# Middle blocks of a fused attention and two-layer kernel: seven-product joins through PSUM accumulation and ScalarE copies

### What is the reference?

```python
# decayed linear attention: 4 batches, 8 heads, 768 positions, head size 64
state = gamma * state + k[t] v[t]^T ;  y[t] = scale * q[t] state
x = y as [3072, 512]
# first layer (where the change acts): 512 -> 2048 -> 512
h = x @ w_in
g = where(h >= 1, h, where(h <= -1, 0, (h + 1) ** 2 / 4))
x2 = g @ w_out
# second layer: 512 -> 1024 -> 512, softmax-weighted unit, normalised
h2 = x2 @ w_in2 ; s = h2 * softmax(h2) ; out = layer_norm(s) * g_ln @ w_out2
```

### Which lines change?

Products 1, 6, 7 and 4 now accumulate in one PSUM place (`chain`), products 5 and 3 in another, product 2 in a third. ScalarE copies four partial sums of each pair into h (P1, U2 = P1 + P6, P5, and the finished h21); VectorE does three joins in a pair instead of seven additions. The order of products becomes 1, 2, 6, 5, 3, 7, 4, and the down products are issued in halves (two of the four accumulators each) between them. The gate has a tensor of its own, where it shared one with the low part of g, so the clamp waits for the low part and no longer for the down product. The splits of x move in the orders of ScalarE and VectorE, and loads of the weight sums are issued in another order.

```diff
-P_ORDER = (1, 2, 7, 6, 5, 3, 4)
+P_ORDER = (1, 2, 6, 5, 3, 7, 4)
+COPIES = ("P1", "U2", "P5", "h21")
+JOINS = ("h11", "h12", "h22")
...
-    split_in_place("g", [P, 2, BLK])
+    split("g", [P, 2, BLK])
+    plain("g_raw", [P, 2, BLK])
...
-        half_bank = [hb[n // 2][:, n % 2 * HALF:(n % 2 + 1) * HALF] for n in range(4)]
-        P_PLACE = {1: 0, 2: 1, 6: 2, 7: 3, 5: 0, 3: 1, 4: 2}
+        chain = hb[0][:, LEFT_T]
+        P_PLACE = {1: chain, 6: chain, 7: chain, 4: chain, 2: hb[1][:, LEFT_T], 5: hb[1][:, RIGHT_T],
+                   3: hb[1][:, RIGHT_T]}
+        P_OPENS = (1, 2, 5)
...
# TensorE, one product
-                                  start=k == 0 and i == 0, stop=k == 1 and i == 2)
+                                  start=p in P_OPENS and k == 0 and i == 0, stop=k == 1 and i == 2,
...
# TensorE, one pair
+                f1_before, f0, f1 = (divmod(blk * FT1 + 2 * p - n, FT1) for n in (3, 2, 1))
                 if q:
-                    pe.wait_ge(sem["taken1"], 7 * q)
+                    pe.wait_ge(sem["part1"], copied(q - 1, "h21"))
...
                 product(1, block_of(first, 0), "b11")
+                if q:
+                    pe.wait_ge(sem["taken1"], joined(q - 1, "h12"))
+                else:
+                    down(*f0, (0, 1))
+                    pe.wait_ge(sem["gmax"], SEVEN[0] * FT1)
                 have("b21")
                 product(2, block_of(first, 1), "b21")
...
+                if q:
+                    down(*f1_before, (2, 3))
+                pe.wait_ge(sem["part1"], copied(q, "P1"))
+                have("t2")
+                product(6, sums(1), "t2")
+                pe.wait_ge(sem["taken1"], joined(q, "h11"))
+                have("t1")
+                product(5, sums(2), "t1")
+                attention(blk + 1, 4 * p)
+                if q:
+                    down(*f0, (0, 1))
+                else:
+                    down(*f0, (2, 3))
+                attention(blk + 1, 4 * p + 1)
+                pe.wait_ge(sem["part1"], copied(q, "P5"))
+                have("b22")
+                product(3, sums(3), "b22")
                 have("t3")
                 product(7, sums(0), "t3")
...
                 if q:
-                    down(*divmod(blk * FT1 + 2 * p - 2, FT1))
...
+                    down(*f0, (2, 3))
+                else:
+                    down(*f1, (0, 1))
+                pe.wait_ge(sem["taken1"], joined(q, "h22"))
                 have("t4")
                 product(4, block_of(second, 1), "t4")
                 attention(blk + 1, 4 * p + 2)
-                down(*divmod(blk * FT1 + 2 * p - 1, FT1))
+                if q:
+                    down(*f1, (0, 1))
                 attention(blk + 1, 4 * p + 3)
...
# ScalarE, one pair
+                if q:
+                    square(*divmod(blk * FT1 + f - 1, FT1))
+                    copy_product(q, "P1")
+                    high(*divmod(blk * FT1 + f - 1, FT1))
                 if p == 1:
                     evacuate(blk - 1)
...
+                x_parts_now("b11", "b21")
+                copy_product(q, "U2")
+                copy_product(q, "P5")
+                x_parts_now("t2", "t1", "b12", "b22")
                 square(blk, f)
+                x_parts_now("t3")
                 high(blk, f)
+                copy_product(q, "h21")
+                x_parts_now("t4")
...
             def high(blk, f):
                 wait(act, sem["gmax"], blk * FT1 + f + 1)
+                wait(act, sem["g_used"], blk * FT1 + f - 1)
...
# VectorE, the clamp
-                wait(dve, sem["g_used"], n - 1)
+                wait(dve, sem["g_lo"], n - 1)
...
# VectorE, one pair
+                if q:
+                    dve.wait_ge(sem["part1"], copied(q - 1, "h21"))
+                    dve.wait_ge(sem["taken1"], joined(q - 1, "h22"))
+                    clamp(*divmod(blk * FT1 + f - 1, FT1))
+                    larger(*divmod(blk * FT1 + f - 1, FT1))
+                    dve.wait_ge(sem["gmax"], blk * FT1 + f - 1)
+                    join(q, "h11")
                 if p == 1:
                     evacuate(blk - 1)
...
+                x_parts_now("b11", "b21")
                 attention(blk + 1, 4 * p)
                 attention(blk + 1, 4 * p + 1)
...
+                join(q, "h12")
+                dve.wait_ge(sem["taken1"], joined(q, "h12"))
                 clamp(blk, f)
...
+                join(q, "h22")
+                x_parts_now("t2", "t1", "b12", "b22")
                 larger(blk, f)
...
+                x_parts_now("t3", "t4")
                 attention(blk + 1, 4 * p + 2)
                 attention(blk + 1, 4 * p + 3)
```

More of the change, by code:

```diff
@@ L70, in made, with copied, joined @@
     return len(P_ORDER) * q + P_ORDER.index(product) + 1
+def copied(q, name):
+    return len(COPIES) * q + COPIES.index(name) + 1
+def joined(q, name):
+    return len(JOINS) * q + JOINS.index(name) + 1
 def pair_number(blk, p):
@@ L89, in x_parts @@
     return sum(7 if n in SEVEN else KT for n in range(1, blk + 1))
-X_ORDER = (("t3", "b11", "b21", "t2", "t1", "b22", "t4"), ("b11", "b21", "t3", "t2", "t1", "b22", "t4"))
+X_ORDER = (("t3", "b11", "b21", "t2", "t1", "b22", "t4"), ("b11", "b21", "t2", "t1", "b22", "t3", "t4"))
 LAST_X = ("b11", "b21", "b12", "b22")
@@ L168, in place @@
     plain("scratch", [P, 1])
-    plain("warm", [P, BLK // 2])
     for name in STATISTICS:
@@ L198, in place @@
     plain("w_pair", [P, 2, 512])
+    mem["warm"] = put("warm", [P, BLK // 2], at=cursor[0])
     plain("h", [P, 2, BLK])
@@ L247, in first_phase @@
     x3, h, s = mem["x3"], mem["h"], mem["s"]
-    part, part7 = h[:, 0, RIGHT_T], h[:, 1, RIGHT_T]
     Y_PART = {"b11": y[:, 0:2, LEFT_T], "t1": y[:, 0:2, RIGHT_T], "b12": y[:, 0:2, RIGHT_T], "b21": y[:, 2:4, LEFT_T],
@@ L279, in first_phase @@
         acc = [bank(f"acc{m}") for m in range(KT)]
-        half_bank = [hb[n // 2][:, n % 2 * HALF:(n % 2 + 1) * HALF] for n in range(4)]
-        P_PLACE = {1: 0, 2: 1, 6: 2, 7: 3, 5: 0, 3: 1, 4: 2}
+        chain = hb[0][:, LEFT_T]
+        P_PLACE = {1: chain, 6: chain, 7: chain, 4: chain, 2: hb[1][:, LEFT_T], 5: hb[1][:, RIGHT_T],
+                   3: hb[1][:, RIGHT_T]}
+        P_OPENS = (1, 2, 5)
         def of_product(p):
-            return half_bank[P_PLACE[p]]
+            return P_PLACE[p]
+        h11, h12, h21, h22 = h[:, 0, LEFT_T], h[:, 0, RIGHT_T], h[:, 1, LEFT_T], h[:, 1, RIGHT_T]
         def gelu_in(blk, f):
@@ L436, in _ @@
                     if more:
-                        load_sum(q + 1, 0)
                         load_sum(q + 1, 1)
+                        load_sum(q + 1, 2)
                     if p == 2:
@@ L447, in _ @@
                     if more:
-                        load_sum(q + 1, 2)
                         load_sum(q + 1, 3)
+                        load_sum(q + 1, 0)
                     if p == 1:
@@ L551, in product @@
                         last = mm(of_product(p), weights(ww, k), x_part(block, xx)[:, k, :],
-                                  start=k == 0 and i == 0, stop=k == 1 and i == 2)
+                                  start=p in P_OPENS and k == 0 and i == 0, stop=k == 1 and i == 2,
+                                  skip_group_check=p not in P_OPENS)
                 last.then_inc(sem["products1"], 1)
@@ L575, in pair @@
                 product(1, block_of(first, 0), "b11")
+                if q:
[3 more added lines that the diff above has]
+                    pe.wait_ge(sem["gmax"], SEVEN[0] * FT1)
                 have("b21")
                 product(2, block_of(first, 1), "b21")
-                if q == 0:
-                    down(*divmod(blk * FT1 + 2 * p - 2, FT1))
-                    pe.wait_ge(sem["gmax"], SEVEN[0] * FT1)
+                if q:
[15 more added lines that the diff above has]
+                product(3, sums(3), "b22")
                 have("t3")
                 product(7, sums(0), "t3")
-                have("t2")
-                product(6, sums(1), "t2")
-                attention(blk + 1, 4 * p)
                 if q:
[L588 to L596, removed]
+                    down(*f0, (2, 3))
+                else:
+                    down(*f1, (0, 1))
+                pe.wait_ge(sem["taken1"], joined(q, "h22"))
                 have("t4")
@@ L605, in up @@
                 if blk > SEVEN[0] and f < 2:
-                    pe.wait_ge(sem["taken1"], 7 * LAST_Q)
+                    pe.wait_ge(sem["taken1"], joined(LAST_Q - 1, "h22"))
+                    pe.wait_ge(sem["part1"], copied(LAST_Q - 1, "h21"))
                 else:
@@ L636, in first_up, with down @@
                 last.then_inc(sem["h_ready"], 1)
-            def down(blk, f):
+            def down(blk, f, ms=range(KT)):
                 wait(pe, sem["g_lo"], blk * FT1 + f + 1)
@@ L641, in down @@
                     wait(pe, sem["w_out_lo"], f + 1)
-                for m in range(KT):
+                for m in ms:
                     if f == 0 and blk:
@@ L648, in down @@
```

(55 more changed lines are left out.)

### What does the profiler show before the change?

How to read it: one execution, slowest core, us unless ns; L and a number is a source line. 1 busy time by engine, 2 the same in 40 slices (tenths; PEclk the granted TensorE clock), 3 DMA queues, 4 the chain that set the end, 5 groups by cost and what they waited for, 6 DMA issues and landing times.

```text
span 849.3 us, 14132 instructions
## 1 busy us (share of the span) xinstructions
PE 844.6 (99%) x5396; PEld 720.6 (85%) x5396; DVE 549.5 (65%) x1020; ACT 355.6 (42%) x557; POOL 294.6 (35%) x278
## 2 busy tenths in 40 slices
PE   9999999999999999999999999999999999999998
PEld 7788888888988889889988888888888888888886
DVE  5655567756755486545854563567888888898831
ACT  2444343323322243222522232356465766775642
POOL 2688555445323242324312122236441112321000
PEclk9999999999999999999999999999999999999999
DMA  9934448764444444444353414200166654456351
GB/s 333 386 105 145 136 157 304 270 213 135 150 137 139 128 133 149 141 138 133 119 167 113 125 37 149 100 25 25 39 212 177 173 168 150 149 183 180 122 175 61
DMA packets 75588, 129.14 MB, mean 152 GB/s; under 512 B 7552, under 2 KB 25984, under 8 KB 75520
## 3 DMA queue, kind: packets, MB, share of 16 engines
q1 hardware_dynamic: 74944, 127.71, 46.5%
q10 hardware_dynamic: 576, 0.52, 0.2%
HBM read 94.65 MB, written 33.55 MB: 151 GB/s over the span
## 4 chain that ended last, share of the span: by engine, by line
PE 98%; DMA 1%; SPq 0%; ACT 0%; issue 0%
PE acc L647 32%; PE h L551 19%; PE o_ps L1458 15%; PE p L1350 13%; PE h L617 10%; PE att L494 3%; PE att L505 2%; PE att L529 1%; PE att L519 1%; DMA q<-in_q 1%; PE acc L505 0%; PE h L634 0%; SPq L323 0%; PE h L494 0%; ACT o L1477 0%
## 5 line engine op out<-in xcount | busy, mean ns | idle before, releaser
L647 PE MATMUL acc<-g_hi,w 128*128 128x512 f32 x768 | 258.7, 398 | 0.0
L1123 POOL TENSOR_TENSOR g_lo<-g_raw,g_hi 128x512 fp32r<-128x512 f32 x96 | 130.5, 1360 | 313.2 <-ACT g_hi L691 313.2
L647 PEld LDWEIGHTS acc<-g_hi,w 128*128 128x128 f32 x768 | 144.1, 188 | 35.8 <-issue 3.4
L761 ACT ACTIVATE g_raw<-g_raw,half_bias 128x512 f32<-128x512 f32 x96 | 69.2, 721 | 234.1 <-DVE g_raw L973 234.1
L986 DVE TENSOR_TENSOR h<-h 128x256 f32<-128x256 f32 x192 | 81.0, 422 | 111.1 <-PE h L551 79.8
L647 PE MATMUL acc<-g_lo,w 128*128 128x512 f32 x384 | 150.1, 391 | 0.0
L691 ACT ACTIVATE g_hi<-g_raw 128x512 fp32r<-128x512 f32 x96 | 60.7, 632 | 86.4 <-DVE g_raw L978 86.4
L551 PE MATMUL h<-x_hi,s 128*128 128x256 f32 x512 | 93.8, 281 | 0.0
L973 DVE TENSOR_SCALAR g_raw<-h 128x512 f32<-128x512 f32 x96 | 51.5, 536 | 60.3 <-PE acc L647 59.1
L978 DVE TENSOR_TENSOR g_raw<-h,g_raw 128x512 f32<-128x512 f32 x96 | 68.1, 709 | 23.9 <-ACT g_raw L761 23.9
L551 PEld LDWEIGHTS h<-x_hi,s 128*128 128x128 f32 x512 | 81.1, 189 | 2.4
(11 more groups left out here) (140 smaller groups left out, 1497.9 us busy)
## 6 DMA issues: line engine op xcount, KB each, us to landing
s<-w_sums SPq DMA_DIRECT2D x128, 256.0 KB, 2.8
z<-zq SPq DMA_DIRECT2D x24, 512.0 KB, 2.8
zt<-z SPq DMA_DIRECT2D x92, 128.0 KB, 3.0
kT<-in_kT SPq DMA_DIRECT2D x24, 256.0 KB, 3.3
q<-in_q SPq DMA_DIRECT2D x24, 256.0 KB, 2.8
v<-in_v SPq DMA_DIRECT2D x24, 256.0 KB, 3.6
w_sums<-s_made SPq DMA_DIRECT2D x6, 1024.0 KB, 5.1
x2T<-y SPq DMA_DIRECT2D x24, 256.0 KB, 3.8
```

What stands on the lines that cost most here:

```text
L647: last = mm(acc[m][:, :], ww, gg[:, f % 2, :], start=f == 0 and t == 0, stop=f == FT1 - 1 and t == 2)
L761: nc.scalar.activation(gate[:, f % 2, :], gate[:, f % 2, :], ACT.Square, bias=half_bias[:, 0:1], scale=0.5).then_inc(sem["squared"], 1)
L1123: tt(g[1][:, f % 2, :], gate[:, f % 2, :], g[0][:, f % 2, :].bitcast(F32), ALU.subtract)\
```

### What were the times without the change?

| quantity | value |
|---|---|
| median of three runs | 850.6 us |
| profiled execution, span | 849.3 us |
| PE (matmul) busy | 844.6 us, 99% |
| PEld (weight load) busy | 720.6 us, 85% |
| DVE (VectorE) busy | 549.5 us, 65% |
| ACT (ScalarE) busy | 355.6 us, 42% |
| POOL (GpSimd) busy | 294.6 us, 35% |
| granted TensorE clock, mean | 1.000 |
| chain that ended last, by engine | PE 98%, DMA 1% |
| middle blocks | about 116 to 505 us of the span |

### Did it help?

The kernel now needs 1.5% more time.

The kernel after takes 863.57 us (median of four runs, 861.84 to 864.54), the kernel before 850.51 us (four runs, 849.64 to 850.92). The ratio is 1.0152, 95% interval 1.0138 to 1.0166: the change makes the kernel 1.5% slower, 13.1 us. The profiled execution after took 861.84 us, with a span of 860.0 us (before: span 849.3 us).

The account below looks back on a forecast made before the run. The prediction took TensorE's matmuls to bound the middle blocks completely; waits at block changes and acc evacuation summed to +4 to +5 us, taken as +3.4 for overlap, giving 854.0 us (849.5 to 859.0).

Parts of the forecast that it names:

- no term on the minus side: Middle blocks: TensorE's matmuls keep number and shapes; work taken from VectorE or given to ScalarE doesn't set the end.
- the strongest way to the other side: TensorE's rate gains as VectorE uses PSUM less: 0.1 us a pair over 32 pairs, 847.4 us; chance of faster 0.12.
- 1.1 us lost at each of three block changes: Last pair of a block: product 1 waits for ScalarE's copy of h21, losing about 1.1 us at each of three changes.
- 0.3 behind in the next pair: Pair after each of three block changes: perhaps 0.3 us more lost behind the 1.1 us.
- TensorE's 3.5 us of work: Product 7 to next product 1: half a down product, product 4, half a down product, 1.4 + 0.7 + 1.4 us.
- the queue in front of the copy of h21: Block change: h22 join, three x splits, maximum, gate copy and the copy itself: 4.2 us, about 4.6 with handovers.
- The copy of h21 behind maximum and gate copy as the reason: Block change: product 1 waits for ScalarE's h21 copy, which stands behind VectorE's maximum (0.69 us) and ScalarE's gate copy (0.63).
- That an ordinary pair meets no wait: Ordinary pairs: each copy or join takes 0.4 us, with a product or half a down product (about 1.4) before its user.
- 0.2 us for the evacuation in four blocks: Evacuation of acc now waits for a down product's second half; it may cost 0.2 us or so in four blocks.
- That some of the +4 to +5 us would overlap, so +3.4: Sum of the losses: +4 to +5 us where no slack is left; some overlap, so +3.4 us was taken.

### Why was the prediction wrong?

The direction was right and the size was not: 854.0 us (849.5 to 859.0) was forecast, 863.57 us measured; +3.4 us against +13.1.

- **Main cause.** The change made TensorE need what ScalarE and VectorE make sooner, while other work stands ahead of it in these two engines' program order. Before, a product waited for additions that had a whole down product (2.75 us) or more in front of the user; now copies and joins have half of one (1.4 us), some with a product besides. TensorE's work did not change: five pairs without a block change take 58.33 us before and after in blocks 2 and 3. With the splits of x at the block changes moved later and the splits of the weight sums of pairs 3 to 7 left out, the kernel took 851.92 us, 11.65 us less, with all joins, copies and halved down products kept. At the block changes the diff both shortened the distances and moved the splits of x; no run gives the share of each. The splits of the weight sums stand at the end of a pair in both kernels, so there only the distances are new.
- **That TensorE bounds the middle blocks and has no term on the minus side**: right. Its rate neither fell nor rose. The forecast named a gain of 0.1 us a pair from less PSUM traffic as the strongest way to the other side; this size came from no row, and the trace shows no such gain.
- **1.1 us lost at each of three block changes, and 0.3 behind in the next pair**: right place, mis-sized. A block change lost 2.45 us. The step that failed is where the count began: it set TensorE's 3.5 us of work from the end of product 7 to the next product 1 against the queue in front of the copy of h21, as if VectorE were ready for the join of h22 at the end of product 7. VectorE was still late with the join of h12, behind the two splits of b11 and b21, which the sum left out. They took 3.14 us together and began late, behind a ScalarE gate copy that had waited for half a down product. So the join of h22 began at 316.07 us, 1.7 us after product 7, and product 4 lost 0.81 us, which the forecast didn't have. Product 1 lost 1.14 us more, and that this looks like the forecast's 1.1 is luck: the queue from the join of h22 to product 1 was shorter than forecast (3.8 us against 4.6), and its start was later. The 0.3 behind came out as 0.26. With the splits of x alone moved later, the three block changes fell from 42.6 to 40.2 us each and the kernel to 855.93 us. That these two splits are slow could be read from VectorE's timeline of the kernel before, just ahead of the row that gave the forecast its 0.68 us (two splits in 3.04 us):

```profile
405.21 3.04 DVE L906 TENSOR_TENSOR x_lo<-y,x_hi 128x512 fp32r<-128x512 f32 x2
```

- **The copy of h21 behind maximum and gate copy as the reason**: only the place where the wait shows. With that copy moved ahead of the gate copy, product 1 no longer waited, product 6 waited 1.36 us, and the kernel took 863.05 us.
- **That an ordinary pair meets no wait**: right for blocks 2 to 4 (five pairs differ by 0.00, 0.00 and 0.01 us), wrong for the first middle block. There the splits of the weight sums (1.05 us on ScalarE, two of 0.68 on VectorE when undisturbed) stand ahead of the clamp, the square and the copy of P1. This and the first pair, behind whose product 4 TensorE has nothing to do until the gate chain ends, were left out of the sum: 2.8 + 2.0 us in the trace. With the splits of the weight sums of pairs 3 to 7 left out, the kernel took 859.06 us, 4.5 us less, and 2.78 us of the block's loss and 0.90 of the first pair's were gone. The other 1.1 us of the first pair is read from the trace only.
- **0.2 us for the evacuation in four blocks**: not seen. The stretches that hold it return to within 0.04 us of the kernel before once the splits of x are moved.
- **That some of the +4 to +5 us would overlap, so +3.4**: the wrong way round. The waits lie one behind another in TensorE's order, and a wait that is taken away in front shows again at the next one.

The trace accounts for 12.2 us of lost time in the middle blocks of an execution that took 861.84 us. The other three runs of the kernel after took 1.7 to 2.7 us longer and have no profile, so this rest isn't placed.

The Trainium skill (PSUM — Partial Sum Buffer, section "Engine vs sequencer instructions") says that the queues of ScalarE and VectorE are strict first-in, first-out. The trace agrees: in the kernel after, the last matmul of product 1 started at 320.57 us, but ScalarE's copy of P1 came only at 322.46 us, directly behind a square (321.83 us) that had waited for a late clamp.

### What carries over to other kernels?

When partial results change from "added at leisure" to "copied before the next accumulation", list for each new wait of the bounding engine everything that the producing engine has ahead of it in program order, in every kind of iteration: the first one, those with preparatory work, and block changes. Here a saving on an engine that had slack (48 us on VectorE) bought nothing, while each new short producer-consumer distance on the bounding engine can turn the other engine's queue order into time. To find the cause of such a wait, move the late producer first: if the wait reappears at the next consumer, the delay lies further back in the queue.

### What did the runs show of the hardware?

- A 128x512 fp32 subtraction on VectorE with both inputs in SBUF takes 0.68 us, but two of them took 3.14 us (1.57 each) at the block change, while GpSimd ran its own back to back. A clamp of 128x512 took 0.41 us or 1.07. GpSimd's timeline in that stretch:

```profile
311.16 1.30 POOL L1166 TENSOR_TENSOR x_sum<-y 128x512 f32<-128x512 f32 x1 [0.17 <-POOL y L1166]
312.63 1.54 POOL L1166 TENSOR_TENSOR x_sum<-y,x_sum 128x512 f32<-128x512 f32 x1 [0.17 <-POOL x_sum L1166]
314.12 1.75 POOL L1152 TENSOR_TENSOR g_lo<-g_raw,g_hi 128x512 fp32r<-128x512 f32 x1
```

  The Trainium skill (SBUF — State Buffer, section "Who interferes with whom") says that VectorE and GpSimd share a pair of ports under an exclusive lock, and that a VectorE instruction with two SBUF inputs contends with a GpSimd instruction that reads SBUF. The trace fits that: the slow splits lie beside GpSimd's instructions, and the split that began at 316.40 and the two from 317.00, with GpSimd at rest, took 0.68 and 0.64 each. The slow clamp (315.08) lies beside a GpSimd instruction too. No run here took GpSimd's work away, so the cause was not tested.
- TensorE's busy share hides short waits. It reads 99% in both kernels, and the busy time even grew by 3.2 us with the same matmuls. In the middle blocks of the kernel after, the view of waits shows 7.6 us of TensorE waits (5.6 for ScalarE, 2.0 for VectorE) where 12.2 us were lost, in part because the modelled ends of the matmuls reach into the gaps (0.65 us printed for a delay of 0.81). The times between the same instructions in the chains of both kernels showed all of it.
- Accumulating three more products into a PSUM place whose partial sum ScalarE reads in between showed no cost on TensorE where the waits were met: 0.71 us for a product of six 256-column matmuls in both kernels, and 58.33 us for the same five pairs.
